# Products of values in two runs of five instead of five runs of two, in an attention kernel with the feed forward woven in

**Trace summary.** How to read it: one execution, slowest core, us unless ns; L and a number is a source line. 1 busy time by engine, 2 the same in 40 slices (tenths; PEclk the granted TensorE clock), 3 DMA queues, 4 the chain that set the end, 5 groups by cost and what they waited for, 6 DMA issues and landing times.

```text
span 983.5 us, 18138 instructions
## 1 busy us (share of the span) xinstructions
PE 950.9 (97%) x6592; PEld 851.9 (87%) x6592; DVE 656.5 (67%) x1628; ACT 415.5 (42%) x984; POOL 500.5 (51%) x592
## 2 busy tenths in 40 slices
PE   5999979999999999999999999999999999999998
PEld 3555558888887878789999999999999999999998
DVE  5999999899989999714433333334857557546644
ACT  4667677666766675423423232323214113102110
POOL 2669888676767675405534343424536416316322
PEclk9999999999999999999999999999999999999999
DMA  7599896868686867577162222221400200201001
GB/s 267 169 281 321 250 293 188 263 170 244 184 263 172 246 181 212 151 211 283 63 253 97 98 97 97 98 93 53 157 3 10 88 1 19 80 1 37 13 1 49
DMA packets 54648, 141.57 MB, mean 144 GB/s; under 512 B 8480, under 2 KB 23840, under 8 KB 52768
## 3 DMA queue, kind: packets, MB, share of 16 engines
q1 hardware_dynamic: 43568, 107.97, 34.3%
q10 hardware_dynamic: 10992, 32.45, 11.6%
HBM read 72.23 MB, written 25.69 MB: 100 GB/s over the span
## 4 chain that ended last, share of the span: by engine, by line
PE 80%; DVE 9%; DMA 4%; SPq 3%; issue 2%; ACT 1%; ACTq 0%; POOL 0%
PE psum L921 18%; PE psum L823 13%; PE psum L879 12%; PE psum L864 12%; PE psum L933 10%; PE psum L785 8%; PE psum L766 6%; SPq L588 3%; DMA zbuf<-ybuf 3%; DVE nmx L1198 3%; DVE e_ring L1211 2%; DVE g_raw L1244 1%; DMA k_raw<-k 1%; DVE ybuf L1230 1%; DVE raw_a L1304 1%
## 5 line engine op out<-in xcount | busy, mean ns | idle before, releaser
L1422 POOL TENSOR_TENSOR g<-g_raw,g 128x288 fp32r<-128x288 f32 x160 | 132.8, 841 | 218.7 <-ACT g L1067 202.8
L1451 POOL TENSOR_SCALAR e_ring<-e_ring,rden,uni 128x576 f32<-128x576 f32 x144 | 118.8, 825 | 55.3 <-DVE rden L1222 50.1
L766 PE MATMUL psum<-ks,qs 128*128 128x288 f32 x640 | 125.5, 322 | 11.5 <-DVE qs L1187 9.2
L1024 ACT ACTIVATE e_ring<-psum,nmx 128x576 f32<-128x576 f32 x144 | 106.7, 741 | 68.2 <-DVE nmx L1198 67.8
L766 PEld LDWEIGHTS psum<-ks,qs 128*128 128x128 f32 x640 | 95.3, 190 | 35.7 <-issue 29.8
L1063 ACT ACTIVATE g_raw<-psum 128x288 f32<-128x288 f32 x128 | 52.6, 411 | 169.1 <-PE psum L864 158.6
L1198 DVE TENSOR_REDUCE nmx<-psum 128x1 f32<-128x576 f32 x144 | 108.7, 755 | 20.2 <-PE psum L766 19.7
L1244 DVE SCALAR_TENSOR_TENSOR g_raw<-g_raw,beta_sb,psum 128x288 f32<-128x288 f32 x128 | 65.2, 512 | 82.7 <-ACT g_raw L1063 81.8
L1211 DVE SCALAR_TENSOR_TENSOR e_ring<-psum,thr,e_ring 128x576 f32<-128x576 f32 x144 | 114.9, 798 | 2.3 <-ACT e_ring L1024 2.1
L1230 DVE STREAM_TRANSPOSE ybuf<-e_ring 128x576 f32<-128x576 f32 x144 | 110.6, 768 | 0.0
L879 PE MATMUL psum<-g,w_b 128*128 128x288 f32 x768 | 104.6, 295 | 3.9 <-POOL g L1422 3.9
(11 more groups left out here) (91 smaller groups left out, 1383.1 us busy)
## 6 DMA issues: line engine op xcount, KB each, us to landing
zbuf<-ybuf SPq DMA_DIRECT2D x96, 180.0 KB, 4.1
zbuf<-ybuf SPq DMA_DIRECT2D x96, 144.0 KB, 4.3
xy<-xs SPq DMA_DIRECT2D x12, 1152.0 KB, 5.3
raw_a<-weights SPq DMA_DIRECT2D x49, 256.0 KB, 6.4
q_raw<-q ACTq DMA_DIRECT2D x16, 576.0 KB, 5.2
k_raw<-k ACTq DMA_DIRECT2D x15, 576.0 KB, 7.9
xs<-x_hl SPq DMA_DIRECT2D x28, 288.0 KB, 6.3
zbuf<-ybuf ACTq DMA_DIRECT2D x32, 180.0 KB, 5.0
```

The lines of the kernel that those rows point to most:

```text
L766: last = mm(dst, qs[:, par, at:at + P], ks[:, par, part, h, cols], start=(m == 0), stop=(m == 2 * len(terms) - 1))
L1422: sub = lambda out_, a, hi: nc.gpsimd.tensor_tensor(out_, a, hi.bitcast(F32), ALU.subtract)
L1451: nc.gpsimd.tensor_scalar(e, e, rden[:, i:i + 1], uni[:, i:i + 1], ALU.mult, ALU.add)\
```

**Starting point.**

| | before |
|---|---|
| time, median of 3 runs | 991.73 us (989.32 to 993.26) |
| the profiled execution | 985.68 us, span 983.5 us |
| TensorE busy | 950.9 us (97%) |
| VectorE busy | 656.5 us (67%) |
| ScalarE busy | 415.5 us (42%) |
| GpSimd busy | 500.5 us (51%) |
| products of values (line 785) | x640, 103.4 us busy, 419 ns mean |
| scores (line 766) | x640, 125.5 us busy, 322 ns mean |

**Computes.**

```python
def _attn_ref(q, k, v, tau):                     # 4 batches, 8 heads, 576 tokens, 64 wide
    scores = np.matmul(q, k.transpose(0, 1, 3, 2)) / np.sqrt(q.shape[-1])
    thresh = np.max(scores, axis=-1, keepdims=True) - tau
    scores = np.where(scores >= thresh, scores, -1000000000.0)
    scores = scores - np.max(scores, axis=-1, keepdims=True)
    attn = np.exp(scores)
    attn = attn / (np.sum(attn, axis=-1, keepdims=True) + 1e-09)
    return np.matmul(attn, v)

def _moe_ref(x, w_in, w_out, alpha):             # 2304 x 512, hidden 2048
    h = x @ w_in
    g = np.maximum(h, 0.0) + alpha * np.minimum(h, 0.0)
    return g @ w_out

def _moe2_ref(x, w1, w2, w3, w_out):             # hidden 1024
    a = x @ w1
    b = x @ w2
    h = a * b @ w3
    return h @ w_out
```

**Change tried.** The ten value parts of a pair were spread over five steps, two in each, right behind the scores. They now come as two runs of five. In each, two parts stand at the end of a step, behind its units and products, and three at the beginning of the next, ahead of its scores. The split of the attention output (`LAG_X`), its lower part on GpSimd and its store follow one step sooner, and the feed forward starts one step sooner. Units and weight products are shared out anew; their number per pair is the same.

```diff
 LAG_PV = LEAD + 16
-N_PV = 2 * (MAIN + 1)
-LAG_X = [LAG_PV + MAIN // 2 + 1, LAG_PV + MAIN + 1]
+PV_LAST = {0: [0, 1], 2: [5, 6]}
+PV_FIRST = {1: [2, 3, 4], 3: [7, 8, 9]}
+LAG_X = [LAG_PV + 2, LAG_PV + 4]
...
-FILL0 = LEAD + 49
+FILL0 = LEAD + 48
 STEPS = FILL0 + INTER * SPAN + 3
-SHARE = [3, 2, 2, 5, 4, 6, 5, 3, 2]
+SHARE = [2, 1, 5, 6, 4, 6, 5, 2, 1]
...
-PRODUCT_SHARE = [1] + [2] * 15 + [0, 1, 0, 1, 1, 2, 2, 2, 2] * 3
+PRODUCT_SHARE = [1] + [2] * 15 + [1, 0, 1, 0, 2, 2, 1, 2, 2] * 3
...
-                for behind in (1, 6):
+                for behind in (1, 7):
                     n = pair_at(s, LAG_X[1] + behind)
                     if n is not None and by_pool(n) == (behind > 1):
                         store_x(n)
...
             for s in range(STEPS):
+                for at, parts in PV_FIRST.items():
+                    if pair_at(s, LAG_PV + at) is not None:
+                        for part in parts:
+                            values_of(pair_at(s, LAG_PV + at), part)
                 if tile_at(s) is not None:
                     scores_of(tile_at(s))
-                for k in range(N_PV):
-                    if pair_at(s, LAG_PV + k // 2) is not None:
-                        values_of(pair_at(s, LAG_PV + k // 2), k)
                 for ck, kind, x, i in units_at(s):
                     unit(ck, kind, x, i)
                 for i, jt in product_at(s):
                     product(i, jt)
+                for at, parts in PV_LAST.items():
+                    if pair_at(s, LAG_PV + at) is not None:
+                        for part in parts:
+                            values_of(pair_at(s, LAG_PV + at), part)
...
-                n = pair_at(s, LAG_X[1] + 5)
+                n = pair_at(s, LAG_X[1] + 6)
                 if n is not None and by_pool(n):
                     x_lo(n)
```

**Forecast.** TensorE was taken as the limit beside the feed forward (busy 74.02 of 75 us), VectorE as setting the pace before it. Gains of 4.8 + 1 + 0.3 less 1.5 lost gave 4.6 us, so 987.1 us, range 980 to 995.

**Effect.** The kernel now needs 1.7% more time.

The changed kernel takes 1007.9 us (median of 4 runs, 1006.85 to 1011.51) against 990.53 us. The ratio is 1.0172 with a 95% interval of 1.0136 to 1.0207: 17 us slower.

The account below looks back on a forecast made before the run.

Parts of the forecast that it names:

- TensorE's work falls by 4.8 us beside the feed forward: Value products, twelve pairs beside the feed forward: five runs per pair become two, saving 0.4 us each, 4.8 us in all.
- The gap of 4.3 us between score tiles and the 1.1 us after it: TensorE's order of work: two units, five parts and the scores separate score tiles by 4.3 us, then about 1.1.
- the pace "mostly absorbed", 1.5 us: Gaps between score tiles: VectorE stands up to 1.6 us each, has 1.5 us idle per pair to catch up; 1.5 us lost.
- strongest rival: VectorE fails to catch up, passing about 0.8 us per pair to TensorE through masks: 13 us, 998 us; slower given 0.20.
- block waits shrink, 1 us: Value products start behind their step's units, so waits for moved blocks, like one of 1.15 us, shrink: 1 us in all.
- the feed forward one step sooner, 0.3 us gained: Start of the feed forward: one step sooner gives back one step of TensorE's slack before it, 0.3 us.

**Why the prediction was wrong.**

**The main cause.** Five value parts in one run, with two units of the feed forward ahead of them, make score tiles start 4.25 us apart (270.31 - 266.06 in the trace after), in a pipeline in which VectorE needs a tile every 2.7 us (busy 70.71 us for 26 tiles before) and only two fit PSUM. With nothing changed but the two runs of five, the kernel took 1018.35 us against 990.4 (ratio 1.0275, 1.0239 to 1.0310). With the whole change and only the scores put back between the parts, so that the run is cut in two and three, it took 994.58 us: 5.0 us above the kernel before instead of 17.4. That is 12.4 us of the loss. In the profiles it shortened the stretch beside the feed forward from 315.4 to 305.5 us (303.2 before), where the waits for blocks were 2.8 us and fell to 0.2. A second cause acts ahead of the feed forward: waits for moved blocks. With the second run of each pair one step later and the shares moved along, they were gone and that stretch took 118.4 us instead of 124.9 (115.1 before), yet the kernel as a whole was no faster, 1010.51 us.

**What the prediction had right.** It said that TensorE's work falls by 4.8 us beside the feed forward, because a pair has two runs of value parts instead of five. A run of five parts takes 2.84 us from its start to the next scores (267.47 to 270.31), two of them 5.68; ten parts in five runs, 1.23 us each in the trace before, take at most 6.15. That is 0.4 to 0.5 us per pair. Behind the measured price, the Trainium skill (page "TensorEngine Tiling (Array Packing)", section "Key Properties") says that a change of tiling mode drains TensorE, and the value parts are 64 columns wide between matmuls of 128; a fixed 0.17 us per run agrees with it, though no run here isolates a drain. TensorE's busy time beside the feed forward fell by 4.5 us (295.53 to 291.04) with one score tile more in the stretch, and by 5.0 us over the whole kernel though some 3.6 us of lower clock (below) are in it, so the saving was at least as large as forecast. The gap of 4.3 us between score tiles and the 1.1 us after it were also right: 4.25 and 1.03.

**The step that failed: the pace "mostly absorbed", 1.5 us.** The prediction held VectorE's idle time per pair (1.5 us) against the stand per gap (1.6 us) and called the rest small, 1.5 us in all. TensorE's idle time rose by 27.1 us, from 32.6 to 59.7; beside the feed forward alone it rose by 16.7 us (303.20 - 295.53 = 7.7 before, 315.40 - 291.04 = 24.4 after). VectorE did catch up: it stood 1.33 us in one gap (reductions at 267.00 and 271.15) and went into the next one without a stand. What the sum left out is the other side. After each gap TensorE makes two score tiles 1.03 us apart and is ahead of VectorE by a tile, and what it then waits for beside the feed forward is not the masks, the one road that the prediction named (they cost 3.6 us more, all ahead of it), but the activations that VectorE and ScalarE owe the feed forward (up 10.7 us, from 7.3 to 18.0). With the scores between the parts the activation waits were back at 7.4 us, and with the new shares but runs of two they were 6.4. Average load on both engines said that this fits; the order in the program queues said that it did not. The prediction gave the slower outcome as its strongest rival, at 998 us, through masks that cost 13 us. With the two runs of five alone the masks did cost 13.0 us (2.1 before), but the activations cost 18.4 beside them; in the changed kernel the masks cost 5.7.

**The step that failed: block waits shrink, 1 us.** The prediction took the waits of the values for moved blocks to shrink by 1 us. They grew from 3.1 to 13.8 us. The prediction saw the values start behind the units of their step, but the run of the second half still begins only two steps after the first, as before, and now all five parts, and the scores behind them, stand behind the wait. The longest one, in the kernel after:

```profile
129.75 0.77 PE L767 MATMUL psum<-ks,qs 128*128 128x288 f32 x4 [0.73 <-DVE e_ring L1217]
136.16 4.80 PE L786 MATMUL psum<-zbuf,vs 128*64 128x256 f32 x20 [5.65 <-DMA zbuf<-ybuf]
```

In the SyncE queue of the same kernel, the moves of this pair's two halves:

```profile
116.04 3.70 SPq L589 DMA_DIRECT2D zbuf<-ybuf  x6
119.79 1.67 SPq L637 DMA_DIRECT2D xs<-x_hl  x2
121.50 0.74 SPq L610 DMA_DIRECT2D wc<-w_c  x1
122.34 6.44 SPq L589 DMA_DIRECT2D zbuf<-ybuf  x6
```

The stores of x, one step sooner, now stand between the halves: the second set starts 6.30 us after the first, 4.42 before (114.50 - 110.08). With x put back one step this wait was 3.85 us, and with the scores between the parts, where the stores stay in this place, it was 5.92. So the stores account for about 2 us of that wait (5.65 - 3.85; with the old shares, 4.72 with the stores sooner against 2.61 with nothing changed but the two runs). Most of the growth comes with the runs of five themselves: with nothing else changed the block waits were already 11.7 us in all, 8.6 more than before. By what road they do this was only argued: five parts and a tile of scores now stand behind each wait.

**The step that failed: the feed forward one step sooner, 0.3 us gained.** With only the new shares and the earlier start in the kernel before, it took 998.88 us against 990.4, 8.5 us more, with 5.1 us of waits for x. The earlier start was not run without the new shares, so its own price stays open.

**A cost that the prediction did not have: the clock.** The run behind that wait shows 4.80 us where the others show 2.9. The granted clock in these stretches:

```profile
130.00:134.00 4.00, 0.52 (x4) 0.28 (x3) 4.00 (x15) 3.32 (x10) 1.93 (x2) 0.90 1.03 221
131.90:138.70 6.80, 2.54 (x11) 1.85 (x13) 3.03 (x13) 2.52 (x6) 4.91 (x6) 0.59 1.01 317
```

TensorE had stood idle from 130.5 to 136.16 and was granted 0.59 of full speed over 131.9 to 138.7, that is mostly the lower of its two levels, 1.2 GHz. The run took 4.80 - 2.9 = 1.9 us more than the others, and the last run of values 1.7 more (4.61 us behind a wait of 2.06). The Trainium skill ("TensorE: Matmul & The Clock Gate", "Part 1: The HAM clock gate") says that the slow level is the default and that activity releases it; the trace agrees. Ahead of the feed forward the mean granted clock was 1.00 before, 0.97 in the changed kernel and 0.94 with the two runs alone. There the four waits for blocks ahead of it, 3.00, 3.44, 2.67 and 2.61 us, were followed by runs of 4.60, 4.60, 2.91 and 4.60 us, so the length of the wait alone does not say which run is slow. The profile of before, at 1.00, is a favourable one: in other executions of that kernel the mean granted clock was 0.993 to 1.000, of the changed kernel's 0.988 to 0.995.

**The range.** 980 to 995 us has its upper end below even the rival's 998 us. It has no room for activation waits or for block waits that grow, and the price of a gap was taken from averages over 75 us.

**What stays open.** With the scores put between the parts the kernel was still 0.4% slower than before (ratio 1.0044, 1.0017 to 1.0072), with 9.7 us of block waits (3.1 before) and 2.3 us for copies of y. Which of x sooner, the new shares and the start one step sooner causes that was not separated; the new shares with the earlier start cost 8.5 us in the kernel before and, with x sooner too, gained 10.5 us (1018.35 - 1007.9) where the runs were of five.

**What to carry to other kernels.**

In a pipeline with two buffers, the interval between two products matters, not only the sum per period: before work of several tiles is drawn together on the producer, lay the longest interval it makes beside the consumer's time per tile, here 4.25 against 2.7 us, and look at what the producer asks of the consumer once it has run ahead. A saving of 0.17 us per run did not pay for a break in that rhythm here; break the long run where the next product that the consumer needs is due. Where a run begins with a wait, everything behind it in program order waits too, and an idle stretch of TensorE can be paid a second time at its lower clock, as the 5.65 us here were with 1.9 more.

**What was not expected.**

Two parts of the change that each did nothing beside the runs of five (1018.87 and 1019.53 against 1018.35 us) gave 10.5 us together, and one of them alone, in the kernel before, cost 8.5 us. The waits show how they fit: beside the feed forward the new shares took 6.9 us of mask waits away and brought 6.9 us of waits for x, and x one step sooner removed 6.0 of these. The clock was the other surprise: in the kernel with the two runs alone, three of four waits of about 3 us, ahead of the feed forward, were paid a second time by the work behind them, 1.7 us each (4.60 - 2.9).
